# Attention scores on four quarters of the array, and fewer, wider matmuls on zeros

## The edit

From chunk 2 on, a head's 128 keys are taken in two halves of 64. Each scores matmul then loads 64 rows by 64 columns of weights, a quarter of the array, and writes 64 partitions of its bank; the 128 queries are streamed for either half. There are 16 matmuls in place of 8 for a chunk. The matmuls on zeros are 256 columns wide in place of 128: 5 for 10 before the first scores, 3 for 5 behind them.

```diff
-WARM_UP = 10
-FILL = 5
+WARM_UP = 5
+FILL = 3
...
+                parts = 2 if g >= 2 else 1
                 for a in range(PAIRS):
-                    for half in range(2):
-                        rows = slice(half * D, (half + 1) * D)
-                        mm = pe.matmul(scores(g)[half][:, a * C:(a + 1) * C], k_t(g)[rows, a, :],
-                                       q_t(g)[rows, a, :], start=True, stop=True)
-                        if a == PAIRS - 1:
-                            mm.then_inc(scores_done, 1)
+                    for part in range(parts):
+                        keys = slice(part * P // parts, (part + 1) * P // parts)
+                        for half in range(2):
+                            rows = slice(half * D, (half + 1) * D)
+                            mm = pe.matmul(scores(g)[half][keys, a * C:(a + 1) * C], k_t(g)[rows, a, keys],
+                                           q_t(g)[rows, a, :], start=True, stop=True)
+                            if a == PAIRS - 1 and part == parts - 1:
+                                mm.then_inc(scores_done, 1)
...
-            zeros = state[0][:, 0:2, :].rearrange("p a d -> p (a d)")
+            zeros = state[0][:, :, :].rearrange("p a d -> p (a d)")
...
-                    pe.matmul(psum[:, 6, 0:2 * D], zeros, zeros, start=True, stop=True)
+                    pe.matmul(psum[:, 6, 0:PAIRS * D], zeros[:, 0:P], zeros, start=True, stop=True)
```

## The program it belongs to

```python
# q, k, v: 2 batches, 8 heads, 768 positions, 64 wide
gamma = 1.0 - 2.0 ** (-5.0 - np.arange(H))
for t in range(S):
    state = gamma[None, :, None, None] * state + np.einsum('bhd,bhe->bhde', k[:, :, t], v[:, :, t])
    y[:, :, t] = 1 / np.sqrt(D) * np.einsum('bhd,bhde->bhe', q[:, :, t], state)
x = y.transpose(0, 2, 1, 3).reshape(1536, 512)
h = x @ moe_w_in                                   # 512 -> 2048
x = (np.maximum(h, 0) + np.log1p(np.exp(-np.abs(h)))) @ moe_w_out
h = x @ moe2_w_in
out = (h * np.clip(h + 3, 0, 6) / 6) @ moe2_w_out
```

## Where the time went without the edit

| | |
|---|---|
| time, median of 3 runs | 554.12 us (553.94 to 555.58) |
| the profiled execution | 553.88 us, span 552.0 us |
| TensorE matmul (PE) busy | 546.7 us, 99% of the span |
| TensorE weight load (PEld) busy | 450.4 us, 82% |
| VectorE (DVE), ScalarE (ACT), GpSimd (POOL) busy | 396.8, 276.7, 179.7 us |
| chain that ended last | PE 95%, DMA 2% |
| of it the scores, line 911 | 1% |

### Its profile

The page is one execution under the profiler, slowest core; times in us unless marked ns, Lnnn a source line. Parts: engine busy times, 40 slices in busy tenths (PEclk is TensorE's granted clock), DMA queues, the critical chain, the costliest instruction groups (busy, mean ns, idle before and its releaser), DMA issues.

```text
span 552.0 us, 7885 instructions
## 1 busy us (share of the span) xinstructions
PE 546.7 (99%) x2942; PEld 450.4 (82%) x2942; DVE 396.8 (72%) x605; ACT 276.7 (50%) x455; POOL 179.7 (33%) x207
## 2 busy tenths in 40 slices
PE   8999999999999999999999999999999999999997
PEld 8877777888888888888888888888888888888886
DVE  3785765887978777768666666778788888877653
ACT  1565453776877787766223332544534444434211
POOL 2633210027765566600000000007666777600000
PEclk9999999999999999999999999999999999999999
DMA  8864542223121211222334222232224212221522
GB/s 311 317 229 157 193 151 65 88 77 112 62 73 61 75 62 55 77 77 76 91 100 151 79 89 102 79 113 79 76 75 153 65 52 75 76 78 54 176 76 77
DMA packets 24902, 58.46 MB, mean 106 GB/s; under 512 B 2080, under 2 KB 2080, under 8 KB 24864
## 3 DMA queue, kind: packets, MB, share of 16 engines
q1 hardware_dynamic: 24864, 57.95, 31.7%
HBM read 54.79 MB, written 3.15 MB: 105 GB/s over the span
## 4 chain that ended last, share of the span: by engine, by line
PE 95%; DMA 2%; SPq 1%; POOL 0%; issue 0%; ACT 0%
PE psum L968 31%; PE psum L969 30%; PE psum L970 30%; DMA kv<-kv_in 2%; PE psum L911 1%; PE psum L962 1%; SPq L346 1%; PE psum L929 1%; PE psum L949 1%; SPq L352 0%; POOL k_dec L442 0%; SPq L355 0%; ACT g_c L598 0%; SPq L363 0%
## 5 line engine op out<-in xcount | busy, mean ns | idle before, releaser
L968 PE MATMUL psum<-g_hi,w_out 128*128 128x512 f32 x384 | 150.1, 391 | 0.0
L969 PE MATMUL psum<-g_lo,w_out 128*128 128x512 f32 x384 | 149.4, 389 | 0.0
L970 PE MATMUL psum<-g_hi,w_out 128*128 128x512 f32 x384 | 149.4, 389 | 0.0
L797 DVE TENSOR_TENSOR sums_h<-psum,sums_h 128x512 f32<-128x512 f32 x96 | 64.5, 686 | 44.4 <-PE psum L970 44.4
L458 POOL TENSOR_TENSOR sums<-stage 128x256 f32<-128x256 f32 x16 | 15.3, 957 | 240.1 <-DMA stage<-weights_in 240.1
L968 PE MATMUL psum<-form_hi,w_in 128*128 128x512 f32 x224 | 87.1, 389 | 0.0
L969 PE MATMUL psum<-form_lo,w_in 128*128 128x512 f32 x224 | 87.1, 389 | 0.0
L970 PE MATMUL psum<-form_hi,w_in 128*128 128x512 f32 x224 | 87.1, 389 | 0.0
L968 PEld LDWEIGHTS psum<-g_hi,w_out 128*128 128x128 f32 x384 | 72.1, 188 | 15.9 <-issue 1.2
L970 PEld LDWEIGHTS psum<-g_hi,w_out 128*128 128x128 f32 x384 | 72.1, 188 | 15.1
L969 PEld LDWEIGHTS psum<-g_lo,w_out 128*128 128x128 f32 x384 | 72.1, 188 | 14.7
(11 more groups left out here) (99 smaller groups left out, 784.7 us busy)
## 6 DMA issues: line engine op xcount, KB each, us to landing
stage<-weights_in SPq DMA_DIRECT2D x80, 512.0 KB, 3.8
qk<-qk_in SPq DMA_DIRECT2D x16, 256.0 KB, 3.7
kv<-kv_in SPq DMA_DIRECT2D x6, 512.0 KB, 3.5
qk_lead<-qk_in SPq DMA_DIRECT2D x8, 256.0 KB, 6.8
kv_lead<-kv_in SPq DMA_DIRECT2D x4, 512.0 KB, 7.4
out_t<-raw_b SPq DMA_DIRECT2D x8, 256.0 KB, 4.6
out_t<-g_c SPq DMA_DIRECT2D x4, 256.0 KB, 2.1
table<-table_in SPq DMA_DIRECT2D x1, 518.0 KB, 5.1
```

The lines of the kernel that those rows point to most:

```text
L797: dve.tensor_tensor(to, a, b, op).then_inc(combined, 1)
L968: pe.matmul(to, w[0], x[0], start=start, stop=False)
L969: pe.matmul(to, w[0], x[1], start=False, stop=False)
L970: return pe.matmul(to, w[1], x[0], start=False, stop=stop)
```

## Forecast, written ahead of the run

TensorE, busy 99% of the span, was taken to bound the kernel; 0.35 us saved in chunks 5 to 11, with nothing counted for the lead or the zeros, gave 553.8 us, range 552.9 to 555.0.

## Timing with the edit

Change in run time: +0.34%.

The changed kernel took 556.37 us, median of 8 runs (555.61 to 557.24), against 554.19 us for the kernel before, measured beside it (8 runs). The ratio is 1.0034, 95% interval [1.0024, 1.0043]: slower by 2.2 us at the medians. The profiled execution took 556.71 us.

The account below looks back on a forecast made before the run.

Parts of the forecast that it names:

- The late chunks save 0.05 us each, 0.35 us in all: Scores of chunks 5 to 11 on TensorE: eight quarter steps take 1.04 us against 1.09, saving 7 x 0.05 = 0.35 us.
- Nothing counts in the lead, since chunk 4's update waits for GpSimd and the load: Chunks 2 to 4: earlier scores don't bring forward chunk 4's update, behind GpSimd's key decay and the load; counted as nothing.
- The zeros are swallowed by the same wait: Matmuls on zeros: 1280 warm-up columns kept, 640 to 768 behind the first scores; a tenth or two of a microsecond, swallowed.
- The strongest way to be slower is that records come no faster than 0.068 us: Late chunks' scores: 32 records take 2.18 us, adding 7.6 us, time 561.7 us; slower by over 0.3% got 0.06.

## Afterwards

### Why the prediction was wrong

**The main cause.** In the lead (chunks 0 to 4, worked ahead of the first hidden block), TensorE ran out of instructions. They come by DMA, 256 to a packet of 16,384 bytes, and twice the next ones were not there. The trace of the changed kernel shows two holes in which TensorE stood idle, 1.40 and 1.15 us, inside groups of matmuls that wait for their data only at their head; they end at TensorE's instructions 450 and 706, 256 apart, each 2.5 us after a packet started. The quarter form has twice the instructions for the same scores, and chunks 2 to 4 went from 128 to 160 matmul and weight-load instructions each. In the changed kernel the 256 instructions from number 450 on were worked off from 19.89 to 24.78 us, in 4.9 us; the next ones could be used only at 25.93, 6.0 us after the ones ahead of them. Before, TensorE went from instruction 450 (17.72 us) to 706 (25.89) in 8.2 us, and the packet for the latter had started at 22.0, so by the 2.4 to 2.6 us that all holes show it was usable by 24.6.

From the query decay of chunk 1, which the first loads release, to the first hidden block the changed kernel took 16.86 us and the kernel before 14.63; the 2.23 us between them agree with the loss at the medians (556.37 against 554.19). The two holes make 2.55 us; the kernel before had another wait there, 0.47 us, that the changed one did not have. With whole-head scores in chunks 2 to 4 and everything else changed, the holes were gone, this stretch took 14.63 us and the time was 554.91 us, a ratio of 1.0001 to the kernel before against 1.0034 for the whole change. It took both parts of the change: quarters with the old zeros had a ratio of 1.0010, wide zeros alone 0.9995.

**"The late chunks save 0.05 us each, 0.35 us in all": right for the scores, too much for the kernel.** Eight steps of four quarter matmuls were estimated at 1.04 us from the products with the state; the trace of the changed kernel has 32.91 to 33.95, 1.04 us. But the hidden block behind the scores took 0.03 us longer, and from the first hidden block to the end the kernel took 527.7 us, 527.8 before: some 0.15 us of the 0.35 are left, too little to be seen in the times. Why the hidden block gives part of it back is open.

**"Nothing counts in the lead, since chunk 4's update waits for GpSimd and the load": the step that failed.** It put the lead at nothing, and the lead cost 2.2 us. It was an argument for why earlier scores bring no gain. It was used as if it also meant that more instructions cost nothing. GpSimd's key decay of chunk 4 was done at 23.43 us in the changed kernel, and TensorE stopped at 24.78 with 6 of the update's 16 matmul records made. The prediction looked at matmul durations and semaphores, not at the stream of instructions itself.

**"The zeros are swallowed by the same wait": right alone, wrong together.** The wide zeros alone took 554.44 us, 0.9995 of the time before. But they take 28 instructions out of the first blocks, and in every run with the wide zeros and nothing in place of these 28 the first packet started at 16.55 us or later (14.49 and 15.58 with the old zeros). With whole-head scores this showed as a hole of 0.17 us; with quarters in the lead it became the 1.40 us. The quarters with the old zeros had one hole of 0.85 us and 555.30 us. The instruction 256 ahead of the first hole, number 194, ran at 11.04 us before and at 12.39 in the changed kernel, so about half of the packet's delay (14.49 against 17.39) is that 194 comes later; the packet then started 3.4 and 5.0 us behind it. Why the second is longer is open. The loads keep the DMA engines full in that stretch (a share of 1.00 from 17.40 to 18.50), but that alone does not make it: in the kernel before a later packet started 1.3 us after instruction 706 (25.89 to 27.18) at a share of 1.02.

**"The strongest way to be slower is that records come no faster than 0.068 us": did not happen.** The price would have been 7.6 us in the late chunks. The 32 records took 1.04 us where the 16 took 1.09. The kernel was slower by a way that the prediction didn't name.

**The range.** It reached 0.9 us above the old median, while the kernel before itself spread from 553.9 to 556.4 us over all its runs. The loads of the first microseconds land up to 1.2 us apart in executions with the same start (the query decay of chunk 1 began at 9.54 in one and 10.73 in the other), and a range has to hold that.

The Trainium skill has the rule on this in "Runtime: NRT & Kernel Launch", section "Instruction fetch mechanics": blocks of 256 instructions, fetched while the current one runs, at a cost that is "mostly hidden". The blocks are seen here, as packets of 16,384 bytes and holes 256 instructions apart. The hiding failed here, 1.40 and 1.15 us, with a block worked off in 4.9 us.

### What to carry to other kernels

A matmul that is cut into tiles which fill the same array keeps its streaming time and multiplies its instructions, so count instructions per microsecond as well: here 256 in 4.9 us were more than the packets brought. A wait called "issue" inside a group of matmuls that share one wait at their head is a sign of missing instructions; at the head of a group it can be a wait for data, as in the kernel before. Count TensorE's instructions to it, semaphore instructions too, and look for an instruction packet shortly before its end. If the count at the hole stays the same across variants while the work there differs, it is the instruction stream.

### What the runs showed of the hardware

- From the start of an instruction packet to the first instruction that had waited for it, 2.4 to 2.6 us went by in each hole (2.50, 2.53, 2.40, 2.49, 2.56), with the packet's own transfer taking 1.1 us of it. Ahead of the second hole's end in the changed kernel it was as long although the DMA engines stood nearly idle by then (a share of 0.01 from 24.78 to 25.93); so busy DMA engines are not what makes this part long.
- TensorE's weight loads, matmuls and semaphore instructions all count: holes ended at instruction 450 (changed kernel, wide zeros alone) and 706 (changed kernel, quarters alone, 28 waits in front), whatever work stood there.
- 28 instructions in front that wait on a semaphore already raised, two waits to each, held back TensorE's first matmul by 3.0 us (1.19 to 4.21), 0.11 us an instruction: redundant waits are no free padding.
